# Scores, transposes and value products of an attention stage re-tiled and re-ordered

### Which function is being tuned?

```python
q, k, v: (4, 8, 576, 64)                       # batch, heads, sequence, head size
scores = q @ k.T / sqrt(64)
thresh = max(scores, axis=-1) - tau            # tau = 0.02
scores = where(scores >= thresh, scores, -1e9)
attn = exp(scores - max(scores))
attn = attn / (sum(attn) + 1e-9)
x = attn @ v                                   # to (4, 576, 512)
u = x + (x.T @ U @ V).T                        # U (576, 32), V (32, 576)
y = u + relu(u @ w_ch1) @ w_ch2                # 512 -> 2048 -> 512
gate = sigmoid(causal convolution of y over 5 tokens, by conv_w)
out = (gate * (y @ w_val)) @ w_out             # (4, 576, 512), float32
```

### What was edited?

Query blocks become four of 128 rows and one that starts at row 448 and computes 128 rows of scores, of which only the last 64 are transposed, weighed and normalised. The scores are three products (high by high, low by high, high by low) with a contraction over 64 partitions: partitions 0 to 63 give the first 288 keys in one bank, 64 to 127 the last 288 keys in the other. GpSimd prepares queries for all 128 partitions and half of the keys for each half. The transposes are cut into pairs of 64-row tiles into two banks, ten for a full step where the kernel before had ten of 128 rows; ScalarE copies them in two instructions (four blocks, then six) in place of three. The value products go to a bank of a free score pair. The threshold of two units is computed by one VectorE instruction in place of two on ScalarE. TensorE, ScalarE and VectorE each get a new order. The last three steps keep the old tiling of transposes.

```diff
-Q_START = [0, 128, 256, 384, 480]
-Q_ROWS = [128, 128, 128, 96, 96]
-QB = len(Q_ROWS)
+Q_START = [0, 128, 256, 384, 448]
+QB = len(Q_START)
 STEPS = PAIRS * QB
+LAST_TURNS = STEPS - 3
...
+def new_queries(m):
+    return slice(TAIL if m % QB == QB - 1 else 0, P)
...
+    def keys_high(hd):
+        return split[:, hd % 6, 1, 0:HALF]
+    def keys_low(hd):
+        return split[:, hd % 6, 1, HALF:S]
+    def col_of(n):
+        return (n + 1) % 6
+    def scores(n):
+        return psum[:, 2 * (n % 3):2 * (n % 3) + 2, 0:HALF]
+    def value_bank(m):
+        return 2 * ((2 * m + 1) % 3) if m < LAST_TURNS else O_BANK
...
     def weigh_values(pe, m):
-        rows, pair = Q_ROWS[m % QB], m // QB
+        new, pair = new_queries(m), m // QB
         if m % QB == 0:
             pe.wait_ge(v_in[pair % 3], 48 * (pair // 3 + 1))
         pe.wait_ge(t_evac, 2 * m + 2)
-        pe.wait_ge(tail_evac, m + 1)
+        if m < LAST_TURNS:
+            pe.wait_ge(probs_done, 2 * m + 5)
+        else:
+            pe.wait_ge(tail_evac, m - LAST_TURNS + 1)
         for kb in range(KM + 1):
             v_block = v_main[:, pair % 3, kb] if kb < KM else v_tail[:, pair % 3]
             for a in range(2):
-                moving = pt[:, m % 3, a * KM + kb, 0:rows] if kb < KM else pt[:, m % 3, 2 * KM, 0:rows]
-                mm = nc.tensor.matmul(psum[D * a:D * a + D, O_BANK, 0:rows],
-                                      v_block[:, D * a:D * a + D], moving,
+                moving = pt[:, m % 3, a * KM + kb if kb < KM else 2 * KM, new]
+                mm = nc.tensor.matmul(psum[D * a:D * a + D, value_bank(m), new], v_block[:, D * a:D * a + D], moving,
                                       start=(kb == 0), stop=(kb == KM))
         mm.then_inc(o_ready, 1)
...
+                hi, q_in, k_in = split[:, hd % 6], raw[:, a, 0], raw[:, a, 1, 0:HALF]
                 nc.gpsimd.tensor_tensor(q_in, q_in, q_scale[:].broadcast_to([P, S]), ALU.mult).then_inc(part_done, 1)
                 until(pool, part_done, parts + 1)
-                nc.gpsimd.tensor_tensor(hi, raw[:, a], one[:].unsqueeze(2).broadcast_to([P, 2, S]),
-                                        ALU.mult).then_inc(part_done, 1)
+                nc.gpsimd.tensor_tensor(head_cols(split, hd % 6), head_cols(raw, a),
+                                        one[:].broadcast_to([P, S + HALF]), ALU.mult).then_inc(part_done, 1)
                 until(pool, part_done, parts + 2)
-                nc.gpsimd.tensor_tensor(k_lo[:, hd % 6], k_in, hi[:, 1].bitcast(F32),
-                                        ALU.subtract).then_inc(part_done, 1)
+                nc.gpsimd.tensor_tensor(keys_low(hd), k_in, keys_high(hd).bitcast(F32), ALU.subtract
+                                        ).then_inc(part_done, 1)
                 until(pool, part_done, parts + 3)
-                nc.gpsimd.tensor_tensor(hi[D:P, 0], q_in[D:P], hi[D:P, 0].bitcast(F32),
-                                        ALU.subtract).then_inc(split_ready, 1)
+                nc.gpsimd.tensor_tensor(q_lo[:, hd % 6], q_in, hi[:, 0].bitcast(F32), ALU.subtract
+                                        ).then_inc(split_ready, 1)
...
             until(pe, probs_done, n - 2)
-            hd, rows = (2 * pair + a) % 6, slice(Q_START[b], Q_START[b] + Q_ROWS[b])
-            for h in range(2):
-                out = psum[0:Q_ROWS[b], 2 * (n % 3) + h, 0:HALF]
-                cols = slice(h * HALF, (h + 1) * HALF)
-                nc.tensor.matmul(out, split[:, hd, 0, rows], split[:, hd, 1, cols], start=True, stop=False)
-                mm = nc.tensor.matmul(out, split[:, hd, 0, rows], k_lo[:, hd, cols], start=False, stop=True)
+            if a:
+                until(pe, o_evac, n // 2 - 2)
+        def score_part(n, product, h):
+            b, hd = n // 2 % QB, 2 * (n // UNITS) + n % 2
+            rows, part = slice(Q_START[b], Q_START[b] + P), slice(D * h, D * h + D)
+            queries = q_lo[part, hd % 6, rows] if product == 1 else split[part, hd % 6, 0, rows]
+            keys = keys_low(hd)[part] if product == 2 else keys_high(hd)[part]
+            return nc.tensor.matmul(psum[:, 2 * (n % 3) + h, 0:HALF], queries, keys,
+                                    start=(product == 0), stop=(product == 2))
+        def score_rows(n):
+            await_queries(n)
+            for product in range(3):
+                for h in range(2):
+                    mm = score_part(n, product, h)
             mm.then_inc(s_ready, 1)
+        def turn_halves(m, block, keys):
+            for h in range(new_queries(m).start // D, 2):
+                part = slice(D * h, D * h + D)
+                mm = nc.tensor.transpose(psum[:, T_BANK + h, block * D:block * D + D], keys[part], ident[part, part])
+            return mm
+        def turn_first(m):
+            pe.wait_ge(probs_done, 2 * m + 1)
+            until(pe, t_evac, 2 * m)
+            for kb in range(KM):
+                mm = turn_halves(m, kb, probs[:, (m + 1) % 3, kb * P:kb * P + P])
+            mm.then_inc(t_ready, 1)
+        def turn_second(m):
+            pe.wait_ge(probs_done, 2 * m + 2)
+            pe.wait_ge(t_evac, 2 * m + 1)
+            for kb in range(KM):
+                start = S + TAIL + kb * P
+                turn_halves(m, kb, probs[:, (m + 1) % 3, start:start + P])
+            turn_halves(m, KM, probs[:, (m + 1) % 3, KM * P:KM * P + P])
+            pe.wait_ge(inv_spread, m + 1)
+            turn_halves(m, KM + 1, inv_cols[:, m % 3]).then_inc(t_ready, 1)
...
-        for i in range(STEPS):
-            if i < 2:
-                run_warm(4)
+        for i in range(2):
+            run_warm(4)
             score_rows(2 * i + 1)
-            if i < 2:
-                run_warm(4)
-            if i == STEPS - 1:
-                transpose_tokens(0)
-                transpose_tokens(1)
-            if i > 1:
-                transpose_main(i - 2, 1)
-                transpose_tails(pe, i - 2)
-            if i + 1 < STEPS:
-                score_rows(2 * i + 2)
-            else:
-                transpose_tokens(2)
-                transpose_tokens(3)
-            if i > 0:
-                transpose_main(i - 1, 0)
-            if i > 1:
-                weigh_values(pe, i - 2)
+            run_warm(4)
+            score_rows(2 * i + 2)
+        turn_first(0)
+        for i in range(2, STEPS - 1):
+            turn_second(i - 2)
+            score_rows(2 * i + 1)
+            score_rows(2 * i + 2)
+            turn_first(i - 1)
+            weigh_values(pe, i - 2)
...
-        def threshold(n):
-            rows, c = Q_ROWS[n // 2 % QB], n % 5
-            act.wait_ge(max_done, n + 1)
-            nc.scalar.activation(thresh[0:rows, c:c + 1], neg_max[0:rows, c:c + 1], ACT.Identity, scale=-1.0,
-                                 bias=neg_offset[0:rows]).then_inc(thr_done, 1)
+            nc.scalar.activation(halves(e_sb[:, n % 2]), scores(n), ACT.Exp,
+                                 bias=neg_max[:, col_of(n):col_of(n) + 1]).then_inc(exp_done, 1)
...
+            until(act, t_ready, 2 * m - 4)
+            nc.scalar.copy(inv_cols[:, m % 3].rearrange("p (a d) -> p a d", a=2),
+                           row_inv[:, c:c + 2].unsqueeze(2).broadcast_to([P, 2, D])).then_inc(inv_spread, 1)
+        def evac_halves(m, a, blocks, turned):
+            act.wait_ge(t_ready, 2 * m + a + 1)
+            first = new_queries(m).start // D
+            out = pt[:, m % 3, blocks].rearrange("p k (c q) -> p k c q", c=2)[:, :, first:2]
+            banks = psum[:, T_BANK + first:T_BANK + 2, 0:turned * D].rearrange("p c (k q) -> p k c q", q=D)
+            nc.scalar.copy(out, banks).then_inc(t_evac, 1)
+        def evac_first(m):
+            evac_halves(m, 0, slice(0, KM), KM)
+        def evac_second(m):
+            evac_halves(m, 1, slice(KM, 2 * KM + 2), KM + 2)
...
+        exponent(0)
+        first_queries_high(2)
         for i in range(STEPS - 1):
+            if i > 0:
+                guard_sums(i - 1)
             if i > 1:
-                spread_inverse(i - 2)
-            threshold(2 * i)
-            exponent(2 * i)
-            if i == 0:
-                first_queries_high(2)
+                evac_second(i - 2)
+            exponent(2 * i + 1)
+            if i > 0:
+                evac_first(i - 1)
+                spread_inverse(i - 1)
             if i % QB == QB - 1:
                 w1_high(i // QB)
-            if i > 1:
-                evac_main(i - 2, 1)
-                evac_tails(act, i - 2)
-            if i > 0:
-                guard_sums(i - 1)
-            threshold(2 * i + 1)
-            exponent(2 * i + 1)
-            if i > 0:
-                evac_main(i - 1, 0)
-        spread_inverse(STEPS - 3)
-        threshold(2 * STEPS - 2)
-        exponent(2 * STEPS - 2)
+            exponent(2 * i + 2)
         guard_sums(STEPS - 2)
...
+        def threshold(first, last):
+            cols = slice(col_of(first), col_of(last) + 1)
```

(175 more changed lines are left out.)

6 lines of the change are left out of this document (removed).

### What does the profiler show before the change?

The page is one execution under the profiler, slowest core; times in us unless marked ns, Lnnn a source line. Parts: engine busy times, 40 slices in busy tenths (PEclk is TensorE's granted clock), DMA queues, the critical chain, the costliest instruction groups (busy, mean ns, idle before and its releaser), DMA issues.

```text
span 820.7 us, 17555 instructions
## 1 busy us (share of the span) xinstructions
PE 814.5 (99%) x6922; PEld 773.2 (94%) x6922; DVE 438.5 (53%) x994; ACT 396.2 (48%) x1020; POOL 401.7 (49%) x294
## 2 busy tenths in 40 slices
PE   8999999999999999999999999999999999999998
PEld 7899888989889899999999999999999999998987
DVE  7999999999999864423232322413224123366231
ACT  7999999999999843212111211212212112334232
POOL 5999877888775100190470831905509248057000
PEclk9999999999999999999999999999999999999999
DMA  6454444334432022000000000000000103122221
GB/s 168 114 131 117 116 100 116 99 87 110 105 87 69 15 74 82 26 1 31 1 30 1 1 30 1 1 30 2 30 1 1 56 14 94 59 84 96 82 81 65
DMA packets 28768, 49.37 MB, mean 60 GB/s; under 512 B 5456, under 2 KB 15248, under 8 KB 28688
## 3 DMA queue, kind: packets, MB, share of 16 engines
q1 hardware_dynamic: 25648, 43.18, 19.8%
q10 hardware_dynamic: 3040, 5.08, 1.7%
HBM read 38.81 MB, written 8.85 MB: 58 GB/s over the span
## 4 chain that ended last, share of the span: by engine, by line
PE 96%; POOL 2%; DVE 1%; DMA 0%; issue 0%; SPq 0%; ACT 0%; POOLq 0%; ACTq 0%
PE psum L181 11%; PE psum L833 8%; PE psum L832 8%; PE psum L834 8%; PE psum L819 8%; PE psum L817 8%; PE psum L818 8%; PE psum L338 7%; PE psum L349 7%; PE psum L339 5%; PE psum L1121 2%; PE psum L1122 2%; PE psum L1123 2%; PE psum L1138 2%; PE psum L1139 2%; PE psum L1140 2%
## 5 line engine op out<-in xcount | busy, mean ns | idle before, releaser
L965 DVE SCALAR_TENSOR_TENSOR h_lo<-psum,h_hi 128x288 fp32r<-128x288 f32 x128 | 58.6, 458 | 243.0 <-ACT h_hi L886 243.0
L886 ACT ACTIVATE h_hi<-psum 128x288 fp32r<-128x288 f32 x128 | 52.7, 412 | 254.5 <-PE psum L819 253.8
L819 PE MATMUL psum<-u_split,w_lo 128*128 128x288 f32 x508 | 150.4, 296 | 0.0
L817 PE MATMUL psum<-u_split,w_hi 128*128 128x288 f32 x508 | 150.2, 296 | 0.0
L818 PE MATMUL psum<-u_split,w_hi 128*128 128x288 f32 x508 | 150.0, 295 | 0.0
L1039 POOL TENSOR_TENSOR conv<-x_t,cw 128x576 f32<-128x576 f32 x14 | 16.1, 1153 | 241.0 <-DVE x_t L973 240.4
L584 DVE TENSOR_REDUCE neg_max<-psum 128x1 f32<-128x576 f32 (+1 forms) x160 | 119.2, 745 | 20.2 <-PE psum L339 20.2
L593 DVE SCALAR_TENSOR_TENSOR probs<-psum,thresh,exp_scores 128x576 f32<-128x576 f32 (+1 forms) x160 | 129.3, 808 | 0.0
L435 ACT ACTIVATE exp_scores<-psum,neg_max 128x576 f32<-128x576 f32 (+1 forms) x160 | 118.3, 739 | 0.0
L338 PE MATMUL psum<-qk_split 128*128 128x288 f32 (+1 forms) x320 | 103.7, 339 | 1.2 <-DVE probs L593 0.4
L817 PEld LDWEIGHTS psum<-u_split,w_hi 128*128 128x128 f32 x508 | 95.6, 188 | 0.7
(11 more groups left out here) (135 smaller groups left out, 1917.7 us busy)
## 6 DMA issues: line engine op xcount, KB each, us to landing
qk_raw<-in_qk SPq DMA_DIRECT2D x60, 288.0 KB, 4.3
out<-o_sb ACTq DMA_DIRECT2D x17, 256.0 KB, 2.0
v_main<-in_v SPq DMA_DIRECT2D x16, 256.0 KB, 4.5
w_stage<-in_w SPq DMA_DIRECT2D x16, 256.0 KB, 2.8
conv<-in_w SPq DMA_DIRECT2D x16, 256.0 KB, 2.6
conv_dram<-conv SPq DMA_DIRECT2D x7, 576.0 KB, 2.8
gates<-conv_dram SPq DMA_DIRECT2D x7, 576.0 KB, 3.7
w_val_stage<-in_w_val SPq DMA_DIRECT2D x4, 256.0 KB, 3.1
```

Source lines behind the costliest of these rows:

```text
L817: nc.tensor.matmul(out, w1_hi[:, cols], u_hi[:, half, d], start=(d == 0), stop=False)
L819: mm = nc.tensor.matmul(out, w1_lo[:, cols], u_hi[:, half, d], start=False, stop=(d == DB - 1))
```

### How long did it take before?

| | before |
|---|---|
| device time, median of 3 | 822.62 us (822.57 to 822.89) |
| span of the profiled execution | 820.7 us |
| busy share PE, PEld | 99%, 94% |
| busy share DVE, ACT, POOL | 53%, 48%, 49% |
| granted TensorE clock, every slice | 9 tenths or more of full speed |

### What happened to the run time?

Slower: a run takes 6.6% more time than it did.

The changed kernel takes 876.79 us (median of 4 runs, 876.74 to 876.92) against 822.7 us before: 1.0657 times as long, 95% interval 1.0642 to 1.0672, or 54.1 us more. The profiled execution has a span of 875.0 us. The change made the kernel 6.6% slower.

A forecast was written before the change was run, and what follows sets the result against it. The prediction took a loop through ScalarE and VectorE to bound the attention step: 3 x 3.58 + 3.4 + 4.05 = 18.2 us per five steps against 17.1, +17 us over 16 pairs, giving 839 us, range 818 to 851.

The forecast's parts named there:

- the price of the threshold on VectorE: Attention stage, VectorE: one threshold, waiting for the maximum's end and holding up the weights, estimated at 0.25 us.
- the short block: Attention step where ScalarE's copy of transposed blocks is about 0.2 us less, so VectorE bounds at 3.4 us.
- VectorE's bound: Attention stage: VectorE's own work with the threshold needs about 3.4 us a step, setting the short block.
- The loop through ScalarE: Attention step: first maximum, exponential, copy, spread of inverses, second exponential, second weights and two handovers, 3.58 us.
- the copy of w1: ScalarE copy once in five attention steps, about 0.47 us inside the loop, making that step 4.05 us.
- TensorE stopped being the bound: Attention stage: with 64-row tiles overlapping, three score products for four and narrower transposes, TensorE was expected to stop bounding.
- The faster ending: Alternative outcome: threshold and copies cost less, step some 3.3 us, kernel about 814 us; chance of faster 0.22.

### Why was the prediction wrong?

The forecast was slower, 839 us with a range of 818 to 851; the kernel takes 876.8 us. The direction was right, and so was one of two causes; the sum lacked its largest term.

- **The main cause of the measured time is the threshold as a tensor_scalar on VectorE, which is held until a running GpSimd instruction ends.** With that one instruction replaced by a reduction of the same size in the same place, the kernel took 849.4 us in place of 876.8: 27.4 of the 54.1 us. In the changed kernel the threshold takes 0.23 us when unheld and up to 1.46 us otherwise, and all 28 long ones between 25 and 310 us end 0.01 to 0.03 us after a GpSimd instruction. What follows moves along: weights, normalisation, the scores that wait for the normalisation, and with them the next maximum. In the kernel before the thresholds were on ScalarE, and moving them to VectorE was enough to take it from 822.7 to 861.0 us. This agrees with the Trainium skill, page "SBUF — State Buffer", section "Who interferes with whom": VectorE and GpSimd share a pair of ports as an exclusive lock, `tensor_scalar` can enter a mode that takes it, and `tensor_reduce` on trn2 never contends. Here the tensor_scalar of two elements was held for up to 1.2 us and the reduction never was (153 to 157 ns in all 81 instances); no run shows in which mode the tensor_scalar ran.
- **The step that failed: the price of the threshold on VectorE, "I estimate 0.25 us", with VectorE alone at about 3.4 us a step and so below the other loop.** It was priced by its own length, as if VectorE were alone. Unheld it added 0.44 us to VectorE's chain (0.66 us from the start of a maximum to the start of the next weights became 1.10), since the maximum has to end before it and it before the weights. With it as the shorter reduction the short block took 3.64 us, where 3.4 was forecast as VectorE's bound. The holds, 22.4 us of excess over the stage, had no term at all. GpSimd was busy for 78% of the time from 100 to 200 us before the change, and that figure was at hand; it should have raised the question which VectorE instructions can wait for GpSimd.
- **The loop through ScalarE was forecast rightly and is the second cause.** The forecast followed a step through first maximum, exponential, copy of four blocks, spread, second exponential and second weights and had 3.58 us, 3.4 in the short block, 4.05 with the copy of w1, 18.2 for five. With all thresholds left out, so that this loop set the step, the steps took 3.62, 3.44 and 4.14 us, five 18.45 us, and the kernel 844.9 us: 22.2 us above before, where 17 were forecast. The 3.44 us of the short block is near the forecast for another reason than the forecast gave: VectorE's work with a threshold was to set it, and here, with no threshold, this loop did. Halving the copy inside the loop brought 11.0 us, and moving the copy of w1 out of it 8.2 us (849.4 to 841.3).
- **A second loop was left out.** The change puts the value products into a bank of a free score pair, so the next scores wait for VectorE's normalisation: for 15.8 us of the 100 us from 100 to 200 us, in every step. Normalisation, scores, two maxima, threshold and weights add up to 3.71 us, the step of the changed kernel where nothing is held. This loop carries the holds on into the next step. With the threshold as a reduction, 0.08 us shorter, the step fell to 3.62 to 3.65 us.
- **How the 54.1 us divide:** 22.2 us for all of the change but the thresholds (kernel without thresholds less kernel before, which still had its own on ScalarE), 4.6 us for a threshold on VectorE as an unheld reduction (849.4 less 844.9; 0.23 us in five steps, 0.2 of it in the short block), 27.4 us for the tensor_scalar's holds and its own longer time. The division depends on the order in which the parts are removed. Most of the threshold's own time costs nothing in the steps in which the loop through ScalarE is as long.
- **TensorE stopped being the bound, as predicted, and it paid nothing.** Its busy time from 100 to 200 us fell from 100 to 75 us. A pair of 64-row score products starts 0.13 us after the one before, as single products of 128 rows did, so a unit has three such slots in place of four. The gain went into idle time: TensorE now waits for VectorE's normalisation and weights.
- **The faster ending (814 us, a step of some 3.3 us) wasn't reached in any run.** It was to come if the threshold and the copies cost less. Even with no threshold at all and half the first copy missing the steps took 3.41 us or more and the kernel 833.8 us.

What stays open: which property of the tensor_scalar makes it wait. It also reads a second column, `neg_offset`, that the reduction doesn't. The weights too read two things from SBUF, the exponentials and a threshold column, and are not held: in the changed kernel 27 of them between 25 and 310 us lie wholly inside a GpSimd instruction, and none takes more than 0.82 us. No run gave the value products a bank of their own, so what the second loop costs by itself isn't known. It is also not known what the 64-row tiles alone would bring in the old order; that wasn't tried.

### What carries over to other kernels?

Before moving a small instruction to VectorE, look at what GpSimd does at that moment: a tensor_scalar on SBUF of only two elements waited up to 1.2 us for GpSimd, and a reduction or a reciprocal of the same size never did. When a fixed order makes two engines pass work to and fro, write out the round trip (every start to the next start, and every full length where a semaphore stands between): with the thresholds left out it gave the step to about 2% here (3.58 for 3.62 us, 4.05 for 4.14), while busy shares of 70% to 75% on ScalarE and TensorE looked like room. Do it for every such loop, also one that a shared PSUM bank closes. TensorE, the engine that seemed busiest, lost a quarter of its busy time from 100 to 200 us here, and the kernel got slower, because of the holds and of round trips longer than the old step of 3.42 us.

### What did the runs show that was not expected?

- A tensor_scalar of 128 x 2 elements (per partition two) on VectorE lasts 0.23 us, and up to 1.46 us (1.66 us in the old kernel with the threshold moved) when GpSimd runs a tensor_tensor; its end then follows GpSimd's by 0.01 to 0.04 us. A reduction of the same two elements lasted 0.153 to 0.157 us in all 81 instances, and a reciprocal 0.16 us or less.
- The holds fall into step with the kernel: in every pair the same two of five thresholds are long (1.45 and 0.55 us). Moving an unrelated copy on ScalarE changed them to 0.80, 0.58 and 0.40 us and took 7.3 us off their sum, so part of a gain from a re-ordering can come from where the holds fall.
